# A two-layer tail behind attention: five first-layer tiles ahead, a longer lead for VectorE, and the last moves on two queues

**Profiler page.** The page is one execution under the profiler, slowest core; times in us unless marked ns, Lnnn a source line. Parts: engine busy times, 40 slices in busy tenths (PEclk is TensorE's granted clock), DMA queues, the critical chain, the costliest instruction groups (busy, mean ns, idle before and its releaser), DMA issues.

```text
span 516.3 us, 7560 instructions
## 1 busy us (share of the span) xinstructions
PE 493.2 (96%) x2544; PEld 414.9 (80%) x2544; DVE 367.3 (71%) x568; ACT 251.6 (49%) x377; POOL 163.7 (32%) x160
## 2 busy tenths in 40 slices
PE   7799999999999999999999997869999999999985
PEld 7688888888888888888887876758888888888764
DVE  6967766776678667866785165998878888787830
ACT  4257776777677767777774431132223222223211
POOL 7702154325532553145311120423332223232210
PEclk9899999999999999999999999889999999999998
DMA  8025453544354545443612212233322223222231
GB/s 331 16 47 146 135 160 93 175 127 159 94 156 148 159 103 174 125 153 95 181 42 57 66 19 59 35 83 66 73 57 60 59 58 79 54 58 60 51 71 57
DMA packets 101110, 50.87 MB, mean 99 GB/s; under 512 B 90320, under 2 KB 90320, under 8 KB 99152
## 3 DMA queue, kind: packets, MB, share of 16 engines
q1 hardware_dynamic: 101048, 50.39, 36.4%
q10 hardware_dynamic: 24, 0.00, 0.0%
HBM read 33.63 MB, written 4.79 MB: 74 GB/s over the span
## 4 chain that ended last, share of the span: by engine, by line
PE 81%; DVE 8%; SPq 5%; issue 3%; DMA 2%; ACT 1%; POOL 1%; DVEq 0%; POOLq 0%; ACTq 0%
PE ps L913 23%; PE ps L880 16%; PE ps L940 15%; PE ps L926 15%; PE ps L853 8%; SPq L256 4%; PE ps L895 3%; DVE nm L648 1%; DMA X<-x_in 1%; DVE stats L704 1%; DVE oe L734 1%; DVE X L699 1%; DVE KB L637 1%; DVE X L610 1%; POOL V L390 0%
## 5 line engine op out<-in xcount | busy, mean ns | idle before, releaser
L648 DVE TENSOR_REDUCE nm<-ps 128x1 fp32r<-128x576 f32 x144 | 108.4, 757 | 69.7 <-PE ps L853 67.7
L913 PE MATMUL ps<-p_main,V 128*128 128x288 f32 x512 | 146.6, 410 | 0.4 <-DVE nm L648 0.4
L361 POOL TENSOR_TENSOR X<-X,rope 128x1152 f32<-128x1152 f32 x28 | 73.5, 2645 | 131.7 <-DVE w_lo L665 109.6
L502 ACT ACTIVATE p_main<-ps 128x576 f32<-128x576 f32 x128 | 83.4, 651 | 63.3 <-PE ps L880 61.0
L940 PE MATMUL ps<-w_hi,QK 128*128 128x512 f32 x288 | 95.6, 404 | 12.8 <-DVE QK L692 12.8
L913 PEld LDWEIGHTS ps<-p_main,V 128*128 128x128 f32 x512 | 91.2, 192 | 15.1 <-issue 0.7
L880 PE MATMUL ps<-QK 128*128 128x288 f32 x320 | 96.7, 383 | 1.4 <-DMA KB<-nm_row 1.2
L926 PE MATMUL ps<-w_hi,KB 128*128 128x512 f32 x288 | 91.5, 390 | 0.7 <-DVE KB L678 0.7
L940 PEld LDWEIGHTS ps<-w_hi,QK 128*128 128x128 f32 x288 | 56.3, 195 | 27.0 <-DVE QK L692 10.3
L880 PEld LDWEIGHTS ps<-QK 128*128 128x128 f32 x320 | 58.3, 191 | 21.7 <-issue 6.1
L853 PE MATMUL ps<-QK 128*128 128x288 f32 x320 | 67.9, 302 | 3.1 <-POOL QK L371 1.6
(11 more groups left out here) (67 smaller groups left out, 535.4 us busy)
## 6 DMA issues: line engine op xcount, KB each, us to landing
X<-x_in SPq DMA_DIRECT2D x14, 1152.0 KB, 5.1
V<-oe SPq DMA_DIRECT2D x216, 32.0 KB, 1.9
V<-v_in SPq DMA_DIRECT2D x32, 160.0 KB, 2.8
out<-X SPq DMA_DIRECT2D x18, 256.0 KB, 2.3
w_raw<-w_in SPq DMA_DIRECT2D x16, 256.0 KB, 3.1
xT<-oe SPq DMA_DIRECT2D x16, 144.0 KB, 2.4
inv<-inv_rows SPq DMA_DIRECT2D x16, 144.0 KB, 3.0
xT<-oe SPq DMA_DIRECT2D x16, 128.0 KB, 2.3
```

The source lines that it names most:

```text
L361: nc.gpsimd.tensor_tensor(x, x, rope[:, :, :], ALU.mult).then_inc(done, 1)
L502: nc.scalar.activation(dst[:, :].rearrange("p (b c) -> p b c", b=2), score_ps[:, :, 0:HALF], ACT.Exp, scale=SCALE).then_inc(exp_done, 1)
L648: nc.vector.tensor_reduce(nm[g][:, at:at + 1], src[:, :, 0:HALF], AX_XY, ALU.max, negate=True)\
L913: ins = nc.tensor.matmul(o_ps[a][:, half, 0:HALF], v, p[:, half * HALF:(half + 1) * HALF], start=(k == 0), stop=(k == 9))
```

**Starting point.**

- time, median of 3 runs: 515.94 us (515.07 to 518.05)
- profiled execution: its time, its span: 518.07 us, 516.3 us
- TensorE busy (matmuls): 493.2 us, 96% of the span
- VectorE busy: 367.3 us, 71%
- ScalarE busy: 251.6 us, 49%
- GpSimd busy: 163.7 us, 32%
- granted TensorE clock, mean: 0.983 of full speed
- chain that ended last: TensorE 81%, VectorE 8%, SyncE's queue 5%

**Task.**

```python
def _attn_ref(q, k, v):
    ...
    q_rot, k_rot = (rotate(q), rotate(k))
    scale = 1.0 / np.sqrt(D)
    scores = scale * np.matmul(q_rot, k_rot.transpose(0, 1, 3, 2))
    scores = scores - np.max(scores, axis=-1, keepdims=True)
    attn = np.exp(scores)
    attn = attn / (np.sum(attn, axis=-1, keepdims=True) + 1e-09)
    return np.matmul(attn, v).astype(np.float32)

def _moe_ref(x, w_in, w_out, g_ln):
    h = x @ w_in
    h_max = np.max(h, axis=-1, keepdims=True)
    e = np.exp(h - h_max)
    sm = e / (np.sum(e, axis=-1, keepdims=True) + 1e-09)
    solu = h * sm
    mu = np.mean(solu, axis=-1, keepdims=True)
    var = np.mean((solu - mu) ** 2, axis=-1, keepdims=True)
    ln = (solu - mu) / np.sqrt(var + 1e-06) * g_ln
    return (ln @ w_out).astype(np.float32)
```

**Patch.** TensorE does five first-layer tiles before the first second-layer tile, where it did four. From the seventh step on VectorE and ScalarE (and the moves) work on the tile four ahead of the current one, where it was three ahead; the seventh step has two tiles. The first layer of tile 0 sits one score step later in the last pair, the additions of EPS and the scaling of a weight block two and three steps later. Behind the first tile's moves, SyncE reads the last sums first and takes the inverses later; the last two divisions on GpSimd, the two last reciprocals and one weight block on VectorE and the order of VectorE's work for the first three tiles are moved to match. Three of the last tile's twelve moves are issued by ScalarE, the other nine by SyncE.

```diff
--- before.py
+++ after.py
@@ -37,7 +37,8 @@
 MOVES = GROUPS * (GROUPS - 1)
 UPS = 6 * KC
 DOWNS = 3 * FC
-AHEAD = 4
+AHEAD = 5
+CLOSE = 6
 BOTH = 4
 PVS = 10
 WIDE = S + TAIL + S
@@ -216,10 +217,10 @@
                 return max_ps[2 * ((k - STEPS) % 2)], k - 1
             return max_ps[0], k
 
-        def later(t):
-
-            last = TILES - 1 - AHEAD
-            return [] if t >= last else [t + AHEAD, t + AHEAD + 1] if t == last - 1 else [t + AHEAD]
+        def fronts(t):
+
+            tiles = [t + 3] if t < CLOSE else [t + 3, t + 4] if t == CLOSE else [t + 4]
+            return [tile for tile in tiles if tile < TILES]
 
         block = ctx.enter_context(nc.Block())
 
@@ -250,7 +251,7 @@
                     sp.wait_ge(pv_done, PVS * (PAIRS - 1 + t))
                 else:
                     sp.wait_ge(l_lo_done, t - 1)
-                for of in range(GROUPS):
+                for of in range(GROUPS - 1 if t == TILES - 1 else GROUPS):
                     for to in range(GROUPS):
                         if of != to:
                             sp.dma_start(blocks(ln_T[a], to, of), blocks(turned_l[a], of, to)).then_inc(l_moved[a], 16)
@@ -337,19 +338,20 @@
                 if n + 1 < PAIRS:
                     rows_of_b(n + 1)
             move_l(0)
-            inverse_out(PAIRS - 2)
             sums(PAIRS - 1)
             move_o(PAIRS - 1)
+            inverse_out(PAIRS - 2)
+            move_l(1)
             inverse_in(PAIRS - 2)
-            move_l(1)
+            move_l(2)
             inverse_out(PAIRS - 1)
-            move_l(2)
-            inverse_in(PAIRS - 1)
             for t in range(TILES):
                 sp.wait_ge(y_taken, t + 1)
                 sp.dma_start(out_d[t * P:(t + 1) * P, :], y[t % 2][:, :]).then_inc(stored[t % 2], 16)
-                if t + 3 < TILES:
-                    move_l(t + 3)
+                for tile in fronts(t):
+                    move_l(tile)
+                if t == 1:
+                    inverse_in(PAIRS - 1)
             for a in range(2):
                 sp.wait_ge(stored[a], TILES // 2 * 16)
 
@@ -443,9 +445,9 @@
             for t in range(TILES):
                 power(t)
                 stay(t)
-                if t == 1:
+                if t == 3:
                     divide(PAIRS - 2)
-                if t == 4:
+                if t == 6:
                     divide(PAIRS - 1)
 
         @block.scalar
@@ -576,12 +578,13 @@
                             copy_keys(n + 1, 1)
                         if s == 3 and n + 1 < PAIRS:
                             copy_keys(n + 1, 0)
-                        if s == 4:
+                        if s == (6 if n == PAIRS - 1 else 4):
                             add_eps(n - 1)
+                        if s == (7 if n == PAIRS - 1 else 4):
                             w_high(n - 1)
                     if s == 5:
                         take_o(n, 0)
-                    if s == 3 and n == PAIRS - 1:
+                    if s == BOTH and n == PAIRS - 1:
                         exp_h(0)
                     if s == 6 and n + 2 < PAIRS:
                         high(n + 2, 0)
@@ -589,15 +592,26 @@
                         second_queries(n + 2, 0)
             take_o(PAIRS - 1, 1)
             w_high(PAIRS - 1)
-            add_eps(PAIRS - 1)
             exp_h(1)
             ln_high(0)
+            add_eps(PAIRS - 1)
             exp_h(2)
             for t in range(TILES):
-                if t + 3 < TILES:
+                if t <= CLOSE:
                     exp_h(t + 3)
-                if t + 1 < TILES:
+                if t + 1 < TILES and t != TILES - 4:
                     ln_high(t + 1)
+                if t >= CLOSE and t + 4 < TILES:
+                    exp_h(t + 4)
+                if t == TILES - 5:
+                    ln_high(t + 2)
+                if t == TILES - 4:
+                    act.wait_ge(l_turned, TILES)
+                    act.wait_ge(l_lo_done, TILES - 2)
+                    for to in range(GROUPS - 1):
+                        last = (TILES - 1) % 2
+                        nc.scalar.dma_start(blocks(ln_T[last], to, GROUPS - 1), blocks(turned_l[last], GROUPS - 1, to))\
+                          .then_inc(l_moved[last], 16)
                 take_y(t)
 
         @block.vector
@@ -790,37 +804,46 @@
             split_x(1)
             w_low(PAIRS - 3)
             h_max(0)
-            w_low(PAIRS - 2)
             norm(0)
             split_x(2)
             scale(0)
             turn_l(0)
             invert(PAIRS - 2)
+            w_low(PAIRS - 2)
             w_low(PAIRS - 1)
             h_max(1)
             split_x(3)
             norm(1)
-            scale(1)
-            invert(PAIRS - 1)
-            turn_l(1)
-            ln_low(0)
             h_max(2)
             split_x(4)
+            scale(1)
+            turn_l(1)
             norm(2)
+            ln_low(0)
             scale(2)
             turn_l(2)
-            for t in range(TILES):
-                if t + 3 < TILES:
-                    h_max(t + 3)
-                if t + 5 < TILES:
-                    split_x(t + 5)
-                if t + 3 < TILES:
-                    norm(t + 3)
-                if t + 1 < TILES:
+            invert(PAIRS - 1)
+            for t in range(CLOSE):
+                h_max(t + 3)
+                split_x(t + 5)
+                norm(t + 3)
+                ln_low(t + 1)
+                scale(t + 3)
+                turn_l(t + 3)
+            for t in range(CLOSE, TILES - 1):
+                for tile in fronts(t):
+                    h_max(tile)
+                    if tile == fronts(t)[0]:
+                        ln_low(t + 1)
+                    norm(tile)
+                    if tile == TILES - 1:
+                        ln_low(t + 2)
+                    if tile + 2 < TILES:
+                        split_x(tile + 2)
+                    scale(tile)
+                    turn_l(tile)
+                if t > TILES - 4:
                     ln_low(t + 1)
-                if t + 3 < TILES:
-                    scale(t + 3)
-                    turn_l(t + 3)
 
         @block.tensor
         def _(pe):
@@ -955,12 +978,12 @@
                         row_scores(0, STEPS - 1)
                     for i in maxima(n, s)[0]:
                         row_scores(n + 1, i)
-                    if n == PAIRS - 1 and s <= 2:
-                        if s == 0:
+                    if n == PAIRS - 1 and 1 <= s <= 3:
+                        if s == 1:
                             pe.wait_ge(w_lo_done, 2 * KC)
                             pe.wait_ge(max_taken, STEPS * PAIRS)
                         for i in range(UPS // 3):
-                            up(0, s * (UPS // 3) + i)
+                            up(0, (s - 1) * (UPS // 3) + i)
                     if s == 0:
                         if n >= 1:
                             weigh(n - 1, 9)
@@ -984,9 +1007,9 @@
             for t in range(TILES):
                 for i in range(DOWNS):
                     down(t, i)
-                for tile in later(t):
+                if t + AHEAD < TILES:
                     for i in range(UPS):
-                        up(tile, i)
+                        up(t + AHEAD, i)
 
 
 def rope_tables():
```

**Predicted.** TensorE was taken to bound the second stage, at two times 5.44 us per pair of tiles. Waits of 12.8 us plus 5.3 us of clock gave 18.1 us at most; less 3 us left over, 515.9 - 15 = 501 us, range 498 to 506.

**Outcome.** Run time went down by 3.8%.

| | before | after |
|---|---|---|
| time, median of 4 runs each | 517.00 us (515.07 to 518.22) | 497.84 us (497.40 to 498.01) |
| ratio after / before | | 0.9617, 95% interval 0.9594 to 0.9641 |
| span of the profiled execution | 516.3 us | 495.6 us |
| mean granted TensorE clock | 0.983 | 0.993 |

The kernel became faster, by 3.8% (3.6% to 4.1%), and the two medians are 19.2 us apart.

The account below looks back on a forecast made before the run.

Parts of the forecast that it names:

- TensorE's waits and its clock are what can be won: Second stage: TensorE loses 12.8 us in five waits for VectorE's low part, plus 5.3 us of slowed clock.
- a fifth first-layer tile fills the front's waits: Front of the second stage: an extra first-layer tile fills 5.44 us where the first result was awaited for 4.2 us.
- the end's waits go because VectorE has the last tile earlier, and by a second queue: Last tile: VectorE starts 4.3 us sooner, three moves on another queue save 2.0 us; 6.3 us against 4.2 us of waits.
- I leave 3 us for a rest at the first result and at the last tile: Allowance of 3 us for leftover waits at those two places, where only about 1 us is to spare.
- the 18.1 us that the forecast called the most: Second stage, upper limit of the gain: 12.8 us of TensorE's waits plus 5.3 us of clock.
- The clock and the restarts: TensorE's slowed clock behind long waits: 2.0 us, as much again behind the 4.4 us wait, about 1.3 behind the first.
- The feared wait at the seventh step: Slower case: two VectorE tiles while the queue lags, TensorE waiting about 4 us at three or four tiles: 519 us; 0.02.

**Why the change gained more than was forecast.**

**The main cause.** The change took 497.8 us against 517.0 us because TensorE, which bounds the two layers at 5.44 us for each of their tiles, no longer waits there at all: 12.8 us of waits in front of five second-layer tiles are gone (each for the low part, the piece of the tile's input that VectorE makes last), and with them the slow clock that followed three of them. From the second tile's first layer to the last product the kernel before took 210.0 us (303.18 to 513.14) and the one after 190.8 us (301.65 to 492.47), which is 35 times 5.44 us and 0.4 us for the first matmul: no wait is left to take from it. Of the 19.1 us, 12.8 are waits, 5.7 are three tiles that took 7.35 us each instead of 5.44, and 0.6 are two tiles of 5.76 us behind short waits. TensorE's first and last matmul of that stretch, before:
```profile
303.18 0.60 PE L926 MATMUL ps<-w_hi,KB 128*128 128x512 f32 x1
...
512.75 0.39 PE L940 MATMUL ps<-w_hi,QK 128*128 128x512 f32 x1
```
and after:
```profile
301.65 0.60 PE L949 MATMUL ps<-w_hi,KB 128*128 128x512 f32 x1
...
492.08 0.39 PE L963 MATMUL ps<-w_hi,QK 128*128 128x512 f32 x1
```

**That TensorE's waits and its clock are what can be won: right.** The slow clock comes from the idle time: with unused matmuls in the three long waits of the kernel before, the tiles behind them took 5.75 us at a granted clock of 1.00, where they took 7.35 us, at half clock (1.2 GHz) for part of the way: 0.43 us from one to the next, then 0.23 us. This agrees with the Trainium skill, page "TensorE: Matmul & The Clock Gate", section "Loop structure matters more than you think": long waits between matmuls let the array go cold, back-to-back ones keep it warm. But that kernel gained only 2.6 us (0.9950, 0.9931 to 0.9968), not the 4.8 us of its three faster tiles, since time won behind the first wait is lost in the second, whose end VectorE sets. So what a faster clock gives behind a wait is kept only where no later wait takes it up.

**That a fifth first-layer tile fills the front's waits: right in the change, and not the tile's doing alone.** With the fifth tile alone the kernel took 514.1 us (0.9943 of before, where a filled front alone would give about 504 us): TensorE then waits 7.7 us in front of that tile, as VectorE makes its input only after the maximum of the third. With the new order and four tiles as before, it is the first result that is still awaited, for 4.2 us. The new order moves VectorE's work for the second and third tiles forward, and takes the second tile's exponential out from behind the DMA of the last sums. With that one step of ScalarE put back the kernel took 499.4 us, with 2.4 us of new waits. The whole front, with the end as before, took 504.5 us (0.9731, 0.9699 to 0.9762): 2.7 of the 3.8%.

**That the end's waits go because VectorE has the last tile earlier, and by a second queue: right in outcome, with the queue left half out.** The maximum of the last tile does start at once (0.04 us after TensorE's last first-layer matmul, 4.3 us before). But the moves of the tile before it had stood behind a store on SyncE and started 6.5 us after that matmul; now they start 2.5 us after it, and the queue is free for the last tile's moves 0.2 us after VectorE has transposed it (475.51 against 475.35), save for one store of 0.6 us. Both had to move. No run moves one without the other; it is read from the kernel before, where the last tile's transpose ended at 493.73 and the moves of the tile before it left the queue at 493.56 (485.78 and 7.78):
```profile
492.48 1.25 DVE L734 STREAM_TRANSPOSE oe<-X 128x1024 f32<-128x1024 f32 x1
...
494.31 7.79 SPq L256 DMA_DIRECT2D V<-oe  x12
```
By these times VectorE's 4.3 us alone would have left the last moves where they were. The second queue adds little: with all twelve moves on SyncE the kernel took 498.6 us, with one wait of 0.7 us, because the last low part is ready 0.9 us ahead of need in the change. What it saves is time on the queue: nine moves occupy it for 6.08 us, twelve for 7.79. The Trainium skill, page "DMA: Bandwidth & Descriptors", section "Rules for kernel authors", says the same of spreading DMAs over engines: it saves sequencer issue time and no more. The trace agrees on the issue time; bandwidth was not tested here (DMA share 0.13 to 0.33 in the stretches of this stage that are shown).

**The step that failed: "I leave 3 us for a rest at the first result and at the last tile".** The forecast took 15 us off 515.9 us, 501 us in a range of 498 to 506, and the change took 497.8 us: the 18.1 us that the forecast called the most were won in full. The 3 us stood for waits that might be left over, and none was. The first low part was ready at 322.42 us and wanted at 323.67, the second at 332.48 and wanted at 334.55 (forecast: about 1 us from need, and 3 us ahead), the last at 485.99 and wanted at 486.87. VectorE's first two low parts and TensorE's first two results after:
```profile
321.20 1.22 DVE L706 TENSOR_TENSOR QK<-V,QK 128x1024 fp32r<-128x1024 f32 x1
...
323.67 0.39 PE L963 MATMUL ps<-w_hi,QK 128*128 128x512 f32 x1
...
331.26 1.22 DVE L706 TENSOR_TENSOR QK<-V,QK 128x1024 fp32r<-128x1024 f32 x1
...
334.55 0.39 PE L963 MATMUL ps<-w_hi,QK 128*128 128x512 f32 x1
```
Margins of 1 to 2 us are narrow, but input that comes before it is wanted costs nothing. That the margin is small was right; that it costs 3 us had no row behind it.

**Two smaller terms were missing.** The clock and the restarts were put at 5.3 us and are 6.3 us: behind the first wait I put 1.3 us, though the row read for it has 18 matmuls in 5.8 us, 1.7 us more than at full clock, and the whole tile took 7.34 us, 1.9 us more than 5.44; and the restarts behind the two short waits (0.3 us each) were not counted. And the second tile's first layer starts 1.5 us earlier: 0.7 us is a wait for the first tile's low half within the last pair of heads, gone since that tile sits one score step later; the rest lies before it and no run explains it. Another error hides these terms: the waits and the clock were read from an execution of 518.07 us and taken off a median of 515.94 us. The two profiled executions differ by 20.7 us (516.3 and 495.6), so that 18.1 us off 515.9 us gives the measured 497.8 us is partly luck.

**The feared wait at the seventh step, where VectorE gets two tiles at once: it did not come.** VectorE took up the two tiles at 383.44 and 394.58 us and the next at 403.99; the low part behind that one ended at 406.30, and TensorE wanted it at 410.71, 4.4 us later. The fear was right in another place: with four first-layer tiles ahead instead of five, and all else as in the change, the kernel took 521.7 us in one run, with five waits of 2.45 us among its 18.7 us of waits, since VectorE then asks for the newest tile's maximum ahead of the low part wanted next. VectorE's longer lead needs TensorE's fifth tile.

**What to carry to other kernels.**

Where one engine bounds a stage, add up its waits and the slow clock behind them, and look for each at the two things that must be there, input and result: an extra item of work ahead fills a wait only if its own input is made in time, and a longer lead on the helper engine needs as long a lead on the bounding one. At the end of such a stage, compare the time at which the helper is done with the time at which the queue of its DMAs is free, and move both. If each handover comes out even 1 us early by your working, as the tightest one did here (0.9 us), forecast the full sum, and take it off the time of the execution from which its terms were read.

**What the runs showed of the hardware.**

The clock behind a wait isn't the same each time. Behind the wait of 2.8 us ahead of the last tile, 24 matmuls took 7.35 us in the kernel before, 8.63 us in the change with its end put back to that of before (granted clock 0.64), and 5.75 us at full clock in the kernel before with TensorE's fifth tile added alone, where the wait was 2.74 us. Behind waits of 4.2, 4.4 and 7.7 us every profiled tile was slow (7.34 to 8.1 us); behind five waits of 2.45 us none was. A cost of 0 to 3 us for the same wait is a term to carry as a range.

The change with its end put back, last second-layer tile; length, busy time by engine, granted clock.
```profile
491.90:500.60 8.70, 8.62 (x24) 6.54 (x24) 0.03 (x1) 0.00 (x0) 0.00 (x0) 0.64 0.08 30
```
The kernel before with the fifth tile alone, the same tile.
```profile
502.80:508.60 5.80, 5.72 (x24) 4.43 (x24) 0.02 (x1) 0.00 (x0) 0.00 (x0) 1.00 0.12 45
```
The kernel before also spread over 3.9 us (515.02 to 518.94 in 14 runs) and the one after over 0.6 us in its four. That the varying clock spreads such times fits the runs of the kernel before with the fifth tile alone: the four of 513.6 us had a mean granted clock of 0.990, and the three of 516.7 to 517.1 us 0.976. Which of its waits was followed by the slow clock there isn't shown, as only one execution was profiled.
